# Delta-rule attention and two MLP stages: two units in the inverse at once, the outputs' matrix a unit later

### What does this kernel compute?

```python
def _attn_ref(q, k, v, beta) -> np.ndarray:
    B, H, S, D = q.shape                                  # 4, 8, 768, 48
    k_n = k / (np.linalg.norm(k, axis=-1, keepdims=True) + 1e-06)
    state = np.zeros((B, H, D, D), dtype=np.float32)
    y = np.zeros_like(q)
    for t in range(S):
        kt, vt, bt = (k_n[:, :, t], v[:, :, t], beta[:, :, t, None])
        y[:, :, t] = np.einsum('bhd,bhde->bhe', q[:, :, t], state)
        v_old = np.einsum('bhde,bhd->bhe', state, kt)
        state = state + bt[:, :, :, None] * np.einsum('bhd,bhe->bhde', kt, vt - v_old)
    return y.astype(np.float32)

def _moe_ref(x, w_in, w_out) -> np.ndarray:               # 3072 tokens, 384 -> 2048 -> 384
    h = x @ w_in
    g = h * (1.0 / (1.0 + np.exp(-h)))
    return (g @ w_out).astype(np.float32)

def _moe2_ref(x, w_gate, w1, w2) -> np.ndarray:           # 8 experts, 384 -> 1024 -> 384
    logits = x @ w_gate
    P = np.exp(logits - logits.max())
    for _ in range(8):
        P /= P.sum(1, keepdims=True) + 1e-09
        P /= P.sum(0, keepdims=True) + 1e-09
        P *= N / E
    out = np.zeros((N, D), dtype=np.float32)
    for e in range(E):
        out += P[:, e:e + 1] * (np.maximum(x @ w1[e], 0.0) @ w2[e])
    return out
```

### What was edited?

A period has 7 slots in place of 14, and there is one period more (28 for 27). In each period TensorE carries two units through the inverse, half of it apart: the earlier unit `l` through doublings 4 and 5 and the merge, the later unit `e` through doublings 1 to 3; the first product of the next unit `x` stands in the last slot. The products of the two units alternate, so a unit takes a step in nearly every slot, and the MLP's pieces in a slot are about twice as large (2 or 3 tiles of the wide layer, or 6 or 7 steps of the narrow one). X, Z, IP and the diagonal blocks `ad` exist twice, A's halves three times. The solve, the outputs and the state follow one period later (`d` is unit n-2) and all use bank pA; the bank set free takes the products for X. P's product is separated from A's and made for unit `l`, after its queries have been transposed; each then has 128 columns where one product had 256. The low halves of A and P are made by VectorE instead of GpSimd, each in two instructions of 128x512. The MLP's parts begin at period 4 in place of 3, the normalisation of K still stands in every even period, and the split of the MLP's weights is spread over periods 0 to 3.

```diff
-    SLOTS = 2 * LEV + 2
+    SLOTS = LEV + 1
...
-            kqh = [ab(f"kqh{i}", [128, NP, 2, C], F16) for i in range(3)]
-            kql = [ab(f"kql{i}", [128, NP, 2, C], F16) for i in range(3)]
+            kh = [ab(f"kh{i}", [128, NP, C], F16) for i in range(3)]
+            kl = [ab(f"kl{i}", [128, NP, C], F16) for i in range(3)]
+            qh = ab("qh", [128, NP, C], F16)
+            ql = ab("ql", [128, NP, C], F16)
...
-            ap32 = ab("ap32", [128, H, 2 * C], F32)
-            aph = [ab(f"aph{i}", [128, H, 2 * C], F16) for i in range(2)]
-            apl = [ab(f"apl{i}", [128, H, 2 * C], F16) for i in range(2)]
-            ad = ab("ad", [128, H, HC], F16)
-            scratch = ab("scratch", [128, (LEV + 3) * C], F16)
-            X = ab("X", [128, H, HC], F16)
-            Z = ab("Z", [128, H, HC], F16)
-            IP = ab("IP", [128, H, HC], F16)
+            kbh = [ab(f"kbh{i}", [128, H, HP], F16) for i in range(3)]
+            kbl = [ab(f"kbl{i}", [128, H, HP], F16) for i in range(3)]
+            a32 = ab("a32", [128, H, C], F32)
+            p32 = ab("p32", [128, H, C], F32)
+            ah = [ab(f"ah{i}", [128, H, C], F16) for i in range(3)]
+            al = [ab(f"al{i}", [128, H, C], F16) for i in range(3)]
+            ph = ab("ph", [128, H, C], F16)
+            pl = ab("pl", [128, H, C], F16)
+            ad = [ab(f"ad{i}", [128, H, HC], F16) for i in range(2)]
+            X = [ab(f"X{i}", [128, H, HC], F16) for i in range(2)]
+            Z = [ab(f"Z{i}", [128, H, HC], F16) for i in range(2)]
+            IP = [ab(f"IP{i}", [128, H, HC], F16) for i in range(2)]
...
-        pA, pB = bank("pA"), bank("pB")
+        pA, pX = bank("pA"), bank("pX")
...
-        pD, pE = pC
+        pB, pD, pE = pX, *pC
...
+        PERIODS = 4 + 2 * NMB
...
+            return range(FT1 * gap // SLOTS, FT1 * (gap + 1) // SLOTS)
...
+            def gram_a(x):
+                pe.wait_ge(s_kl, x.n + 1)
+                if x.n >= 3:
+                    pe.wait_ge(s_pm, 2 * (x.n - 3) + 2)
+                gram(x, kh[x.p3], kl[x.p3], s_gram_a)
+            def gram_p(u):
+                pe.wait_ge(s_ql, u.n + 1)
+                gram(u, qh, ql, s_gram_p)
+            def double_p(u, lev, other, read):
+                if other and read:
+                    pe.wait_ge(s_ip[other.p], 6 * other.k + read)
+                elif other:
+                    pe.wait_ge(s_x0, other.n + 1)
                 if lev == 0:
                     pe.wait_ge(s_ad, u.n + 1)
-                    if u.n:
-                        pe.wait_ge(s_ip, 6 * u.n)
                 elif lev == 1:
                     pe.wait_ge(s_x0, u.n + 1)
                 else:
-                    pe.wait_ge(s_x, 5 * u.n + lev - 1)
+                    pe.wait_ge(s_x[u.p], 5 * u.k + lev - 1)
...
+            def double_xz(u, lev, other, read):
+                if other and read:
+                    pe.wait_ge(s_x[other.p], 5 * other.k + read)
+                    if read < LEV - 1:
+                        pe.wait_ge(s_z[other.p], 4 * other.k + read)
+                    else:
+                        pe.wait_ge(s_zf_top, other.n + 1)
+                        pe.wait_ge(s_zf_bottom, other.n + 1)
+                elif other:
+                    pe.wait_ge(s_zf, other.n + 1)
+                pe.wait_ge(s_ip[u.p], 6 * u.k + lev)
                 if lev == 1:
                     pe.wait_ge(s_z0, u.n + 1)
-                    if u.n:
-                        pe.wait_ge(s_zf, u.n)
                 else:
-                    pe.wait_ge(s_z, 4 * u.n + lev - 1)
+                    pe.wait_ge(s_x[u.p], 5 * u.k + lev - 1)
+                    pe.wait_ge(s_z[u.p], 4 * u.k + lev - 1)
...
+            def doubling(s, x, e, l):
+                if l and s == 0:
+                    double_p(l, 4, e, 0)
+                if e and s == 1:
+                    double_p(e, 1, l, 4)
+                if l and s == 1:
+                    double_xz(l, 4, None, 0)
+                if l and s == 2:
+                    double_p(l, 5, e, 1)
+                if e and s == 2:
+                    double_xz(e, 1, l, 4)
+                if e and s == 3:
+                    double_p(e, 2, l, 5)
+                if l and s == 3:
+                    double_xz(l, 5, e, 1)
+                if l and s == 4:
+                    merge_u(l, e)
+                if e and s == 4:
+                    double_xz(e, 2, l, 5)
+                if e and s == 5:
+                    double_p(e, 3, l, LEV)
+                if l and s == 5:
+                    merge_z(l, e)
+                if x and s == 6:
+                    double_p(x, 0, e, 3)
+                if e and s == 6:
+                    double_xz(e, 3, l, 0)
...
                 pe.wait_ge(s_ul, d.n + 1)
+                pe.wait_ge(s_pl, 2 * d.n + 2)
...
             for n in range(PERIODS):
-                u, d, x, part = unit(n), unit(n - 1), unit(n + 1), part_of(n)
+                x, e, l, d, part = unit(n + 1), unit(n), unit(n - 1), unit(n - 2), part_of(n)
                 for s in range(SLOTS):
-                    if u:
-                        half_step(u, s)
-                    mlp(part, s)
+                    doubling(s, x, e, l)
+                    if d and s == 0:
+                        solve(d)
+                    if d and s == 1:
+                        apply_ia(d)
+                    if d and s == 2:
+                        refine(d)
+                    if d and s == 3:
+                        outputs(d)
+                    if d and s == 4:
+                        state_change(d)
+                    if d and s == 5:
+                        y_to_columns(d)
+                    if l and s == 6:
+                        state_read(l)
                     if x and s == 0:
                         k_columns(x)
-                    if d and s == 1:
-                        solve(d)
-                    if x and s == 1:
-                        q_columns(x)
-                    if d and s == 3:
-                        apply_ia(d)
-                    if x and s in (3, 6):
-                        gram(x, s // 6)
-                    if d and s == 5:
-                        refine(d)
-                    if d and s == 7:
-                        outputs(d)
-                    if d and s == 8:
-                        state_change(d)
-                    if d and s == 9:
-                        y_to_columns(d)
-                    if u and s == 10:
-                        state_read(u)
-                    if n == NU:
+                    if l and s == 4:
+                        q_columns(l)
+                    mlp(part, s)
+                    if x and s == 2:
+                        gram_a(x)
+                    if l and s == 5:
+                        gram_p(l)
...
+            def low_a(x):
+                dve.wait_ge(s_ah, x.n + 1)
+                for part in GROUPS:
+                    nc.vector.tensor_tensor(al[x.p3][:, part, :], a32[:, part, :], ah[x.p3][:, part, :],
+                                            ALU.subtract).then_inc(s_al, 1)
+            def low_p(u):
+                dve.wait_ge(s_ph, u.n + 1)
+                for part in GROUPS:
+                    nc.vector.tensor_tensor(pl[:, part, :], p32[:, part, :], ph[:, part, :],
+                                            ALU.subtract).then_inc(s_pl, 1)
...
             for n in range(PERIODS):
-                u, d, x, part = unit(n), unit(n - 1), unit(n + 1), part_of(n)
-                for s in range(SLOTS + 1):
-                    if u and s < 2 * LEV and s % 2 == 0:
-                        masked(u, s // 2)
-                    if u and s == 2 * LEV:
-                        negate_u(u)
+                x, e, l, d, part = unit(n + 1), unit(n), unit(n - 1), unit(n - 2), part_of(n)
+                for s in range(SLOTS):
+                    if l and s in (0, 2):
+                        masked(l, 4 + s // 2)
+                    if e and s in (1, 3, 5):
+                        masked(e, s // 2 + 1)
+                    if l and s == 4:
+                        negate_u(l)
+                    if x and s == 6:
+                        masked(x, 0)
+                    low_outputs(part if s else part_of(n - 1), (s - 1) % SLOTS)
+                    if d and s == 1:
+                        residual(d)
+                    if d and s == 2:
+                        low_u(d)
+                    if l and s == 3:
+                        bottom_z(l)
                     if d and s == 4:
-                        residual(d)
+                        save_state(d)
+                    if d and s == 5:
+                        low_x(d)
+                    if l and s == 6:
+                        right_side(l)
                     mlp(part, s)
-                    if x and s == 0:
+                    if d and s == 0:
+                        low_p(d)
+                    if n % UB == 0 and n + 2 < NU and s == 0:
```

(202 more changed lines are left out.)

315 lines of the change are left out of this document (137 added, 178 removed).

### What did one profiled run look like?

One profiled execution on the slowest core, in us unless ns is written; L12 is line 12 of the kernel. 1 busy time (PEld: TensorE's weight loads), 2 busy tenths in 40 slices (PEclk: granted clock), 3 DMA queues, 4 the chain that ended last, 5 costly groups with the idle time before them and its releaser, 6 DMA issues.

```text
span 2272.6 us, 56898 instructions
## 1 busy us (share of the span) xinstructions
PE 2157.6 (95%) x24694; PEld 1613.4 (71%) x24694; DVE 1558.8 (69%) x3067; ACT 1001.8 (44%) x1889; POOL 781.2 (34%) x640
## 2 busy tenths in 40 slices
PE   4699999999999989999999999999999999999999
PEld 3577777777777766667777777777666666777776
DVE  7766666666666436777777777777777777777666
ACT  3555555555555434434333333334444334343333
POOL 6344443444434232324332232232232233233122
PEclk9699999999999999999999999999999999999999
DMA  3301110111010020000000000000000000000000
GB/s 96 85 10 23 23 23 17 23 23 23 10 24 13 3 84 1 29 1 29 29 1 29 29 1 29 29 1 29 29 1 29 29 1 29 29 1 1 29 29 29
DMA packets 92826, 54.09 MB, mean 24 GB/s; under 512 B 75776, under 2 KB 89088, under 8 KB 92192
## 3 DMA queue, kind: packets, MB, share of 16 engines
q1 hardware_dynamic: 89712, 44.14, 7.0%
q10 hardware_dynamic: 2864, 6.30, 0.8%
HBM read 45.72 MB, written 4.72 MB: 22 GB/s over the span
## 4 chain that ended last, share of the span: by engine, by line
PE 82%; DVE 9%; ACT 4%; issue 3%; POOL 1%; DMA 0%; DVEq 0%; SPq 0%; POOLq 0%
PE pC L754 17%; PE pM L744 15%; PE pA L754 8%; PE pP L744 8%; PE pZ L744 8%; PE pM L654 7%; PE pM L668 6%; PE pB L754 4%; PE pC L484 2%; PE pP L500 2%; DVE ad L1255 1%; PE pP L515 1%; DVE IP L1268 1%; PE pZ L519 1%; PE pB L614 1%
## 5 line engine op out<-in xcount | busy, mean ns | idle before, releaser
L951 POOL TENSOR_TENSOR mid<-s,mid 128x1024 f16<-128x1024 f32 x144 | 306.7, 2130 | 975.4 <-ACT mid L1162 975.3
L754 PE MATMUL pC<-wop,mid 128*128 128x192 f16 x4608 | 396.5, 246 | 0.0
L744 PE MATMUL pM<-x,wop 128*128 128x512 f16 x1728 | 388.7, 379 | 0.0
L754 PEld LDWEIGHTS pC<-wop,mid 128*128 128x128 f16 x4608 | 381.8, 98 | 0.0
L744 PEld LDWEIGHTS pM<-x,wop 128*128 128x128 f16 x1728 | 169.0, 98 | 204.0
L1151 ACT ACTIVATE h<-pP 128x512 f32<-128x512 f32 x96 | 57.3, 597 | 513.3 <-PE pP L744 513.3
L1162 ACT ACTIVATE mid<-s 128x1024 f16<-128x1024 f32 x192 | 203.0, 1057 | 140.7 <-DVE s L1490 139.1
L654 PE MATMUL pM<-x,mid 128*128 128x256 f16 x1728 | 223.9, 277 | 6.4 <-DVE g L1329 5.5
L893 POOL TENSOR_TENSOR mid<-g,mid 128x256 f16<-128x256 f32 x192 | 130.1, 686 | 279.4 <-ACT mid L1061 279.3
L668 PE MATMUL pM<-mid 128*128 128x256 f16 x1728 | 225.8, 282 | 0.0
L754 PE MATMUL pA<-wop,mid 128*128 128x192 f16 x2304 | 205.8, 246 | 1.7 <-DVE mid L1468 1.6
(11 more groups left out here) (213 smaller groups left out, 3602.3 us busy)
## 6 DMA issues: line engine op xcount, KB each, us to landing
stage<-in_moe_w SPq DMA_DIRECT2D x15, 1536.0 KB, 6.5
k_in<-in_k SPq DMA_DIRECT2D x24, 192.0 KB, 3.5
x<-in_q SPq DMA_DIRECT2D x24, 192.0 KB, 3.5
v_in<-in_v SPq DMA_DIRECT2D x24, 192.0 KB, 2.8
out<-mid SPq DMA_DIRECT2D x12, 384.0 KB, 2.5
x<-in_moe_w_in ACTq DMA_DIRECT2D x1, 3072.0 KB, 12.6
x<-in_moe_w_out ACTq DMA_DIRECT2D x1, 3072.0 KB, 12.8
wop<-in_moe_w SPq DMA_DIRECT2D x1, 1536.0 KB, 11.3
```

The costliest lines, as they stand in the source:

```text
L744: ins = pe.matmul(dst[:, :], a, b, start=kd == 0 and m_ == 0, stop=kd == KD - 1 and m_ == 2)
L754: ins = pe.matmul(bank_[:, i * DH:(i + 1) * DH], a, b, start=start and i == 0 and j == js[0] and m_ == 0, stop=stop and i == 1 and j == js ...
L951: nc.gpsimd.tensor_tensor(aop[:, 1, S1:, j, :], s32[:, g % 2, :, :], aop[:, 0, S1:, j, :], ALU.subtract).then_inc(s_s_lo, 1)
```

### How long did it take before?

| | |
|---|---|
| time, median of 3 runs | 2272.34 us (2269.54 to 2273.5) |
| the profiled execution's own time | 2274.35 us |
| its span | 2272.6 us |
| busy TensorE, VectorE, ScalarE, GpSimd | 95%, 69%, 44%, 34% |
| first and last product of the MLP's wide layer (L654) | start at 108.9 and 823.6 us |

### Did it help?

Change in run time: +1.2%.

The kernel after took 2299.95 us (median of 4 runs, 2296.33 to 2302.26) against 2272.84 us before: a ratio of 1.0121, with a 95% interval of 1.0103 to 1.0138. It is 27 us slower. The span of the profiled execution grew by 25.8 us, from 2272.6 to 2298.4 us.

The account below looks back on a forecast made before the run. TensorE was taken to bound the stage. About 21 us of waits saved, 5 us by the clock and a few at the start made about 28 us: forecast 2245 us, range 2208 to 2280 us.

Parts of the forecast that it names:

- The waits on the inverse's chain go, since a result has a whole slot to come back in: TensorE, 170 to 770 us: 42.6 us of waits should go, results having over 3 us to return instead of about 1.5.
- VectorE gets the low halves, and gates and normalisation fall into the same periods: VectorE, even periods: low halves 2.8 us a unit, gates 6.7 us, normalisation about 4 us; about 28 us asked.
- 19.7 us a unit: VectorE's load before the change, from 389.9 us busy of 600.
- my 2.8: Low halves of A and P on VectorE: four instructions of 128x512 at 692 ns, 2.8 us a unit.
- About 28 us of VectorE is as much as TensorE's share, and half of the 42.6 us of waits returns: Even periods: tiles and masks queue on VectorE, so half of TensorE's 42.6 us of waits returns; about 21 us saved.
- About 5 us from a higher clock: TensorE's granted clock of 0.97 may rise a little with fewer pauses, saving perhaps 5 us.
- A few microseconds saved at the start: Start, where the chain leaves TensorE idle 20 us of 57: a few us saved, despite one period more.
- The strongest way to the other side: VectorE's list in even periods holds TensorE over 4 us in each of 11: 2290 us; chance of slower 0.15.

### Why was the prediction wrong?

I forecast 2245 us, with 0.77 for faster; the change made the kernel slower, 2299.95 us. The main cause of the outcome is VectorE's list in the periods that carry the MLP's wide layer (wide periods; narrow ones carry the other layer): the change put the normalisation of K and the low halves of A and P into it, behind the gates of one slot and ahead of the masks and gates of the next. A gate is VectorE's product of a wide tile with its sigmoid. TensorE waits 8.4 to 9.6 us in each of the eight such periods from 189 to 699 us, which grew from 31.6 to between 38.2 and 40.6 us. Of the 25.8 us by which the profiled span grew, the first nine pairs of a wide and a narrow period cost 21.9 us and a later start of the MLP 10.8 us; 6.9 us came back at the end. With the normalisation alone moved to the other periods the kernel took 2264.49 us, with the low halves alone given back to GpSimd 2257.13 us, and with the same work in another order 2272.99 us.

- *The waits on the inverse's chain go, since a result has a whole slot to come back in.* Right where VectorE is free: in the narrow periods TensorE waits 0 us where it waited 2.5 us, and they fell from 33.3 to 27.8 us. The other 3.0 us are TensorE's busy time. The granted clock, 1.00 there instead of 0.95, can be only a part of that: in wide periods, at 1.00 before and after, the busy time also fell, from 29.6 to 28.7 us, which no run explains.
- *VectorE gets the low halves, and gates and normalisation fall into the same periods; such a period asks about 28 us of VectorE.* The sum came out right, it is busy 27.5 to 28.0 us there, but in part by luck. Its load before was not 19.7 us a unit: it was busy 22.9 and 19.8 us in the two kinds of period, 21.4 on average. The instructions of the low halves took 0.98 and 0.73 us, 3.4 us a unit against my 2.8. The diagonal blocks and the start of Z, which I had left as they were, made up for that: two instructions of 1.32 us and one of 1.18 us a unit before take 0.42 and 0.41 us after, 2.6 us less.
- *About 28 us of VectorE is as much as TensorE's share, and half of the 42.6 us of waits returns.* This step failed. I weighed busy times as if either engine could work whenever it had something to do. VectorE was busy 28.0 us of 38.2 and idle in the other 10, 6.8 of them ahead of gates. There it waited for sigmoids of tiles that TensorE had only just made, or that stood in ScalarE's list behind a copy for which ScalarE in turn waited for VectorE (1.61 us before the last wide tile). The preparations behind the gates then held the next mask, and with it TensorE. Lists in fixed order wait for each other in turn, so the period is longer than any engine's load. From 170 to 770 us TensorE's waits were 74.5 us, where I had let 21 return. That order matters and not the sum alone is shown by the run with the same work ahead of the gates, 27 us faster than the change; it reordered ScalarE's list too, and the two lists' shares in that are open.
- *About 5 us from a higher clock.* Not seen: over the 600 us it is 0.97 as before. Narrow periods run at 1.00, but wide ones between 0.92 and 1.00; one with 8.4 us of waits took 38.6 us at 0.96, another with as much 40.4 us at 0.92. Why the second lost more clock is open.
- *A few microseconds saved at the start.* Wrong in its sign: the first wide product came at 119.6 instead of 108.9 us. There is one period more, and from the second transposes of K on four periods take 91.0 us where three took 82.1. Of these 8.9 us, 6.5 are TensorE's own busy time (55.7 us with 1352 products, for 49.2 us with 1072), so the further period cost mainly its own work, and 2.4 us are waits, which the shorter chains should have cut. VectorE is occupied there, 51.7 of the 57 us from 57 to 114 us against 43.7 before; that this keeps the waits is likely and not shown. With the low halves back on GpSimd the start came at 118.2 us, with both other edits (normalisation moved, preparations first) at 123.8 us; what would shorten it was not tried.
- *The strongest way to the other side: VectorE's list holds TensorE for over 4 us in each of 11 such periods, 2290 us.* That is what happened, with the hold about twice as long; I gave it 0.15.

Two other suspects can be put aside as the cause of the loss. The coarse slots, with two or three wide tiles in a row, were still in all four runs that started from the change, three of which were faster than the kernel before and one as fast. They may still cost something: more than two banks for the wide tiles was not tried. And the one bank for the solve, the outputs and the state costs almost nothing: TensorE's waits at its products sum to under 2 us up to 850 us of the profile.

With the normalisation moved and the preparations ahead of the gates, the same two units in flight took 2238.33 us, a ratio of 0.9848 (0.9833 to 0.9863) to the kernel before. The idea of the change thus holds; where its side work stands turned it into a loss.

### What carries over to other kernels?

Before you count a saved wait, write down for each engine which list items of a stage stand between the result another engine sends and the answer that it waits for; a long item there can cost most of its length, however idle the engine is on average. When a pipeline's phase shifts by one period, look at what was in alternate periods before and now meets: here, moving the normalisation by one period was worth 35 us. Work whose place is free should stand ahead of an instruction that will have to wait, not behind it, unless that instruction is itself awaited: here the new order gave 27 us although the gates' own waits grew by 7.

### What did the runs show of the hardware?

The diagonal blocks and the start of Z on VectorE became about three times as fast, with the same instructions. They took 1316 and 1184 ns on average before, and 420 and 414 ns after. The timeline before shows what ran beside them; VectorE's lines in one narrow period, then GpSimd's:

```profile
295.38 4.33 DVE L1255 TENSOR_TENSOR ad<-aph,ident_h 64x512 f16<-64x512 f16 x2
301.55 0.42 DVE L1263 TENSOR_TENSOR Z<-ad,zmask 128x512 f16<-128x512 f16 x1
```

```profile
295.04 2.13 POOL L856 TENSOR_TENSOR apl<-ap,aph 128x1024 f16<-128x1024 f32 x1 [12.64 <-ACT aph L994]
297.12 2.30 POOL L861 TENSOR_TENSOR apl<-ap,aph 128x1024 f16<-128x1024 f32 x1
```

While GpSimd makes the two low halves, two instructions of VectorE last 4.33 us, about as long as GpSimd's pair; after it, the start of Z takes 0.42 us, where the one of the period before took 2.00 us (from 270.62 us) beside GpSimd's low halves. The Trainium skill, in "SBUF — State Buffer", section "SBUF: two separate sides", says that GpSimd and VectorE (VectorE among others in instructions with two inputs in SBUF) share a pair of ports that one of them holds for a whole instruction while the other blocks. This trace agrees: 4.33 us for two beside GpSimd, 0.85 us for the same two in the kernel after.

Even so, handing the low halves back to GpSimd was worth 43 us: cut into pieces of 512 columns and placed elsewhere in its list, they left the diagonal blocks at 636 ns and the start of Z at 416 ns. The Trainium skill, in "Perfetto Trace Analysis", section "Optimizing Scalar/DVE Operations", warns that moving work between these two engines might not help; in this case it did, 2257.13 against 2299.95 us, because of what the work had stood in front of.
